# Attention's values with the turned probabilities as weights, and the gate weights folded into the values

**Profile.** How to read it: one execution, slowest core, us unless ns; L and a number is a source line. 1 busy time by engine, 2 the same in 40 slices (tenths; PEclk the granted TensorE clock), 3 DMA queues, 4 the chain that set the end, 5 groups by cost and what they waited for, 6 DMA issues and landing times.

```text
span 688.2 us, 12717 instructions
## 1 busy us (share of the span) xinstructions
PE 660.5 (96%) x4576; PEld 595.3 (87%) x4577; DVE 461.6 (67%) x1091; ACT 302.0 (44%) x704; POOL 288.3 (42%) x273
## 2 busy tenths in 40 slices
PE   5899999779999999999999999999999999999996
PEld 4677777669999999999889989988998899899885
DVE  4688888837888888759466556656654765566463
ACT  2778887336778766625133133313322331333120
POOL 4688778162222222134241453155225424531515
PEclk9899999899999999999999999999999999999999
DMA  6635506258787676611010110011012102110003
GB/s 206 236 111 182 182 23 204 100 168 266 239 259 250 227 235 224 207 62 31 30 39 24 62 62 31 31 62 62 25 37 62 36 27 62 61 31 1 1 0 139
DMA packets 30090, 73.98 MB, mean 107 GB/s; under 512 B 5584, under 2 KB 5584, under 8 KB 30032
## 3 DMA queue, kind: packets, MB, share of 16 engines
q1 hardware_dynamic: 28128, 66.84, 29.7%
q0 software_dynamic: 1584, 5.15, 2.1%
q10 hardware_dynamic: 320, 1.22, 0.6%
HBM read 65.64 MB, written 7.55 MB: 106 GB/s over the span
## 4 chain that ended last, share of the span: by engine, by line
PE 80%; DVE 4%; POOL 4%; issue 4%; DMA 3%; ACT 2%; SPq 0%; DVEq 0%; POOLq 0%; ACTq 0%
PE wide L1570 27%; PE bank L1540 16%; PE bank L1419 7%; PE wide L1540 6%; PE wide L1433 6%; PE bank L1421 3%; PE wide L1435 3%; POOL bias L571 3%; PE bank L1494 2%; DMA stages<-in_moe_w 2%; PE bank L1356 2%; PE bank L1340 2%; PE wide L1308 1%; PE wide L1494 1%; ACT probs L712 1%
## 5 line engine op out<-in xcount | busy, mean ns | idle before, releaser
L1260 DVE SCALAR_TENSOR_TENSOR acc<-wide,p,acc 128x512 f32<-128x512 f32 x135 | 101.3, 750 | 72.6 <-PE wide L1570 72.6
L571 POOL TENSOR_TENSOR bias<-cum_bc,cum_col 64x64 f32<-64x64 f32 (+4 forms) x80 | 63.5, 802 | 29.6 <-ACT probs L712 24.3
L640 POOL TENSOR_TENSOR wr1l<-stages,wr1h 128x1024 fp32r<-128x1024 f32 x8 | 19.2, 2403 | 103.4 <-ACT wr1h L789 103.4
L640 POOL TENSOR_TENSOR wr0l<-stages,wr0h 128x1024 fp32r<-128x1024 f32 x7 | 16.8, 2404 | 101.3 <-ACT wr0h L789 101.3
L1570 PE MATMUL wide<-wr0h,hT0l 128*128 128x512 f32 x144 | 56.1, 389 | 0.0
L1570 PE MATMUL wide<-wr0h,hT0h 128*128 128x512 f32 x144 | 56.1, 389 | 0.0
L1570 PE MATMUL wide<-wr1h,hT1h 128*128 128x512 f32 x144 | 56.1, 389 | 0.0
L1570 PE MATMUL wide<-wr1h,hT1l 128*128 128x512 f32 x144 | 56.0, 389 | 0.0
L1570 PE MATMUL wide<-wr0l,hT0h 128*128 128x512 f32 x144 | 56.0, 389 | 0.0
L1570 PE MATMUL wide<-wr1l,hT1h 128*128 128x512 f32 x144 | 56.0, 389 | 0.0
L952 DVE CUSTOM_DVE_ANT_0 bias<-wide,bias 64x64 f32<-64x64 f32 (+4 forms) x80 | 37.0, 485 | 20.8 <-PE wide L1313 13.1
(11 more groups left out here) (304 smaller groups left out, 2112.5 us busy)
## 6 DMA issues: line engine op xcount, KB each, us to landing
stages<-in_moe_w SPq DMA_DIRECT2D x96, 512.0 KB, 4.3
cum_bc<-cum_dram SPq DMA_DIRECT2D x6, 576.0 KB, 8.2
x_rows<-x_slots SPq DMA_DIRECT2D x7, 384.0 KB, 4.5
v_nat<-in_v SPq DMA_DIRECT2D x8, 320.0 KB, 3.0
q_raw<-in_q SPq DMA_DIRECT2D x8, 288.0 KB, 4.1
k_raw<-in_k SPq DMA_DIRECT2D x8, 288.0 KB, 4.8
cum_bc<-cum_dram ACTq DMA_DIRECT2D x2, 576.0 KB, 4.7
x_dram<-x_nat SPq DMA_DIRECT2D x1, 1024.0 KB, 5.8
```

Of the source, the lines that this page charges most:

```text
L571: g.tensor_tensor(bias[u % BIASES][0:R, 0:K], cum_bc[0:R, bass.ds((4 * odd + 2 * pl + hh) * S, K)], cum_col[0:R, i, bass.ds(it * 4 + (2 * ...
L640: g.tensor_tensor(wr[r % 2][1][:, W2AT:ROUND_W], stage[slot], wr[r % 2][0][:, W2AT:ROUND_W].bitcast(F32), ALU.subtract).then_inc(m["w2_lo" ...
L1260: ins = ve.scalar_tensor_tensor(out=acc[:, t, :], in0=y, scalar=p_, in1=acc[:, t, :], op0=ALU.mult, op1=ALU.add)
```

**Timings so far.**

| what | value |
|---|---|
| median of 3 runs | 691.26 us (689.08 to 693.23) |
| the profiled execution's own time | 690.1 us |
| its span | 688.2 us |
| TensorE busy in the span | 660.5 us (96%) |
| busy from 60 to 80 us: PE, DVE, ACT, POOL | 19.66, 16.58, 15.68, 15.93 us of 20 |
| granted TensorE clock from 40 to 120 us | 1.00 |
| values' matmul records (L1356) in the span | 480, 34.4 us busy, 279 ns mean |

**Task.**

```python
scores = scale * np.matmul(q, k.transpose(0, 1, 3, 2))
scores = np.where(causal, -1000000000.0, scores + np.minimum(bias, 0.0))
attn = np.exp(scores - np.max(scores, axis=-1, keepdims=True))
attn = attn / (np.sum(attn, axis=-1, keepdims=True) + 1e-09)
out = np.matmul(attn, v)
x = out.transpose(0, 2, 1, 3).reshape(B * S, H * D)
logits = x @ w_gate                        # 512 x 8; the row's expert is the argmax
...
out[mask] = gate_w[mask, None] * (np.maximum(xe @ w1[e], 0.0) @ w2[e])
...
out += p[:, e:e + 1] * (np.maximum(x @ w1[e], 0.0) @ w2[e])
```

**Patch.** The turned probabilities become the weights (128x128) of the values' matmul and the values move, 64 columns of a head with 8 columns of v times its gate weights beside them. The result has the rows on partitions, so the turn of the outputs and ScalarE's copy of them go. The products of v and the gate weights are made once for a pair: five matmuls with a turned copy of v as weights, which comes from DRAM by a load of its own, and one copy by ScalarE into the values' tile. VectorE normalises out of the values' bank.

```diff
-            v_nat = [sb(f"v_nat{i}", [P, NT, P], F32, a) for i in range(2)]
+            v_gate = [sb(f"v_gate{i}", [P, NT, 2, HEAD_W], F32, a) for i in range(2)]
+            v_raw = sb("v_raw", [P, NT * P], F32, a)
...
-            turn_gate = sb("turn_gate", [P, KD, OUTW], F32, a)
+            gate_w = sb("gate_w", [P, KD, 2 * E1], F32, a)
...
+            load_v_raw(0, 0, wait=False)
+            load_v_raw(0, 1)
             load_qk(1, 0)
...
-            def gather_out(it, u):
-                R = ROWS[unit(u)[1]]
-                act.wait_ge(m["values_ready"], it * PAIR_UNITS + (u + 1))
-                sc.activation(oT[u % 2][:, 0:R], bank[2 + u % 2][:, 0:R], ACT.Copy).then_inc(m["oT_ready"], 1)
+            def copy_vw(it, pl):
+                act.wait_ge(m["vw_ready"], it * 2 + (pl + 1))
+                act.wait_ge(v_loaded[pl], it * 16 + 16)
...
+                sc.activation(v_gate[pl][:, :, :, D:HEAD_W], vw_bank(pl).rearrange("p (i h e) -> p i h e", i=NT, h=2),
+                              ACT.Copy).then_inc(m["vw_copied"], 1)
...
             def step(it, n):
-                turn_u, out_u = age(it, n, 1), age(it, n, 3)
-                if out_u is not None:
-                    gather_out(it, out_u)
+                turn_u = age(it, n, 1)
+                if n < PAIR_UNITS and n % NT == 2:
+                    copy_vw(it, n // NT)
...
-                dve.wait_ge(m["out_turned"], it * PAIR_UNITS + (u + 1))
+                dve.wait_ge(m["values_ready"], it * PAIR_UNITS + (u + 1))
...
-            def turn_out(it, u):
...
-                te.matmul(bank[2 + u % 2][:, 0:OUTW], oT[u % 2][:, :],
-                          turn_gate[:, :, :].rearrange("p c w -> p (c w)")[:, bass.ds(own % 2 * (2 * OUTW) + pl * OUTW, OUTW)],
-                          start=True, stop=True, skip_group_check=True).then_inc(m["out_turned"], 1)
+            def gate_values(it, pl):
...
+                for j in range(NT):
+                    last = te.matmul(vw_bank(pl)[:, j * 2 * E1:(j + 1) * 2 * E1], v_raw[:, j * P:(j + 1) * P],
+                                     gate_w[:, :, :].rearrange("p c w -> p (c w)")[:, bass.ds(it % 2 * (4 * E1) + pl * 2 * E1, 2 * E1)],
+                                     start=True, stop=True, skip_group_check=True)
+                last.then_inc(m["vw_ready"], 1)
...
                 if i == 0:
-                    pe.wait_ge(v_loaded[pl], own * 16 + 16)
+                    pe.wait_ge(m["vw_copied"], own * 2 + (pl + 1))
...
-                for j in range(i + 1):
-                    for h_ in range(2):
-                        last = te.matmul(bank[2 + u % 2][h_ * D:(h_ + 1) * D, 0:R], v_nat[pl][:, j, h_ * D:(h_ + 1) * D],
-                                         pT[h_][u % 2][:, j * R:(j + 1) * R],
+                for h_ in range(2):
+                    for j in range(i + 1):
+                        last = te.matmul(bank[2 + u % 2][0:R, h_ * HEAD_W:(h_ + 1) * HEAD_W], pT[h_][u % 2][:, j * R:(j + 1) * R],
+                                         v_gate[pl][:, j, h_, :],
                                          start=(j == 0), stop=(j == i), skip_group_check=True)
                 last.then_inc(m["values_ready"], 1)
 
             def step(it, n):
-                turn_u, values_u, out_u = age(it, n, 1), age(it, n, 2), age(it, n, 3)
+                turn_u, values_u = age(it, n, 1), age(it, n, 2)
                 if n < PAIR_UNITS:
                     scores(it, n)
+                if n < PAIR_UNITS and n % NT == 2:
+                    gate_values(it, n // NT)
                 if turn_u is not None:
                     turn_probs(it, turn_u)
-                if out_u is not None:
-                    turn_out(it, out_u)
```

More of the change, by code:

```diff
@@ L58, with moe_chain_kernel @@
 ITERATIONS = BH // 4
-OUTW = P + 2 * E1
+HEAD_W = D + E1
+PAIR_W = 2 * HEAD_W
 SPLIT = S // 2
-def moe_chain_kernel(nc, q, k, v, s, wg, w1, w2, dp, u1, u2, out):
+def moe_chain_kernel(nc, q, k, v, v_turned, s, wg, w1, w2, dp, u1, u2, out):
     x_slots = nc.dram_tensor("x_slots", (SLOTS, XROW), F32, kind="Internal").ap()
@@ L116, in moe_chain_kernel @@
             pT = [[sb(f"pT{hh}{i}", [P, NT * P], F32, a) for i in range(2)] for hh in range(2)]
-            oT = [sb(f"oT{i}", [P, P], F32, a) for i in range(2)]
             sums = sb("sums", [P, BH * NT], F32, a)
@@ L176, in moe_chain_kernel @@
             qk_hi qk_lo bias_ready scores_ready max_ready exp_done turned_act turned_dve pT_act pT_dve
-            values_ready oT_ready out_turned sums_eps_ready inv_ready norm_done sums_cleared zeros_ready
+            values_ready vw_ready vw_copied gates_cleared sums_eps_ready inv_ready norm_done sums_cleared zeros_ready
             slots_zeroed wg_loaded r_step ex_done onehot_ready rank_ready route_ready scattered payload_in
@@ L189, in moe_chain_kernel @@
         v_loaded = [sem(f"v_loaded{i}") for i in range(2)]
+        v_raw_loaded = sem("v_raw_loaded")
         stage_full = [sem(f"stage_full{i}") for i in range(4)]
@@ L340, in age, with vw_bank @@
             return u if u < PAIR_UNITS else None
-        PADS = 2 * (1 + NT)
+        PADS = 2 * NT
+        VW_AT = 2 * PAIR_W
+        def vw_bank(pl):
+            return bank[2 + pl][:, VW_AT:VW_AT + NT * 2 * E1]
         def score_parts(i):
@@ L381, in load_v, with load_v_raw @@
                     sp.wait_ge(m["values_ready"], (it * 2 + pl - 1) * NT)
-                sp.dma_start(v_nat[pl][:, :, :].rearrange("p i d -> p (i d)"), v[it * 2 + pl, :, :]).then_inc(v_loaded[pl], 16)
+                sp.dma_start(v_gate[pl][:, :, :, :].rearrange("p i h d -> p (i h d)"), v[it * 2 + pl, :, :]).then_inc(v_loaded[pl], 16)
+            def load_v_raw(it, pl, wait=True):
+                if wait:
+                    sp.wait_ge(m["vw_ready"], it * 2 + pl)
+                sp.dma_start(v_raw[:, :], v_turned[it * 2 + pl, :, :]).then_inc(v_raw_loaded, 16)
             load_qk(0, 0, wait=False)
@@ L392, in _ @@
             load_v(0, 1, wait=False)
-            sp.wait_ge(m["consts"], 20)
+            sp.wait_ge(m["gates_cleared"], 1)
             for hh in range(2):
                 rows = slice(hh * D, hh * D + D)
-                sp.dma_start(turn_gate[rows, :, P + hh * E1:P + (hh + 1) * E1],
+                sp.dma_start(gate_w[rows, :, hh * E1:(hh + 1) * E1],
                              wg.rearrange("(c p) e -> p c e", p=P)[rows, :, :]).then_inc(m["wg_loaded"], 16)
+            load_v_raw(0, 0, wait=False)
+            load_v_raw(0, 1)
             load_qk(1, 0)
@@ L408, in load_iteration @@
                 load_qk(it, 1)
+                load_v_raw(it, 0)
                 load_v(it, 0)
@@ L411, in load_iteration @@
                     load_qk(it + 1, 0)
+                load_v_raw(it, 1)
                 load_v(it, 1)
@@ L508, in _ @@
             g = nc.gpsimd
+            g.memset(gate_w[:, :, :], 0.0).then_inc(m["gates_cleared"], 1)
             g.memset(zeros[:, :], 0.0).then_inc(m["zeros_ready"], 1)
@@ L515, in _ @@
             g.memset(mask[:, :], 0.0).then_inc(m["consts"], 1)
-            g.memset(turn_gate[:, :, :], 0.0).then_inc(m["consts"], 1)
-            pool.wait_ge(m["consts"], 7)
+            pool.wait_ge(m["consts"], 6)
             g.iota(slot_row[:, :], pattern=[[1, TOK]], base=1, channel_multiplier=0,
@@ L539, in _ @@
                             pattern=[[1, P]], channel_multiplier=-1).then_inc(m["consts"], 1)
-            g.affine_select(out=turn_gate[:, :, 0:P], in_=turn_gate[:, :, 0:P], compare_op=ALU.not_equal, fill=1.0, base=0,
-                            pattern=[[0, KD], [-1, P]], channel_multiplier=1).then_inc(m["consts"], 1)
             g.iota(thresholds[:, :, :], pattern=[[0, E1], [TOK, MAXT - 1]], base=TOK, channel_multiplier=0,
@@ L690, in _ @@
                           ACT.Copy).then_inc(m["cum_col_ready"], 1)
-            def gather_out(it, u):
-                R = ROWS[unit(u)[1]]
-                act.wait_ge(m["values_ready"], it * PAIR_UNITS + (u + 1))
-                sc.activation(oT[u % 2][:, 0:R], bank[2 + u % 2][:, 0:R], ACT.Copy).then_inc(m["oT_ready"], 1)
+            def copy_vw(it, pl):
+                act.wait_ge(m["vw_ready"], it * 2 + (pl + 1))
+                act.wait_ge(v_loaded[pl], it * 16 + 16)
+                if not isinstance(it, int):
+                    alone(act)
+                sc.activation(v_gate[pl][:, :, :, D:HEAD_W], vw_bank(pl).rearrange("p (i h e) -> p i h e", i=NT, h=2),
+                              ACT.Copy).then_inc(m["vw_copied"], 1)
             def copy_probs(it, u):
@@ L902, in _ @@
             for i in range(2):
-                ve.memset(oT[i][:, :], 0.0).then_inc(m["pads_zeroed"], 1)
                 for j in range(NT):
@@ L931, in normalise @@
                 R = ROWS[i]
-                dve.wait_ge(m["out_turned"], it * PAIR_UNITS + (u + 1))
+                dve.wait_ge(m["values_ready"], it * PAIR_UNITS + (u + 1))
                 dve.wait_ge(m["inv_ready"], it * PAIR_UNITS + (u + 1))
```

(35 more changed lines are left out.)

**Estimate beforehand.** TensorE was taken to bound the kernel where the change acts: 26 + 9 - 15 = 20 us more work, 3 us back through gaps and drain, so 691 + 17 = 708 us, between 698 and 716.

**Effect.** The edit cost 2.2% of the run time.

| | before | after |
|---|---|---|
| median | 691.92 us of 4 runs (689.08 to 693.23) | 705.60 us of 4 runs (704.91 to 709.28) |
| the profiled execution's own time | 690.1 us | 704.9 us |
| its span | 688.2 us | 703.1 us |
| mean granted TensorE clock | 0.989 | 0.989 |
| TensorE busy from 60 to 80 us, of 20 | 19.66 | 19.96 |

The ratio is 1.0221 with a 95% interval of 1.0191 to 1.0252: slower by 2.2%. The longer attention stage (15.4 us) accounts for the whole difference of the spans (14.9 us); what follows it has not grown.

The account below looks back on a forecast made before the run.

Parts of the forecast that it names:

- the wide load that sets the pace while the moving side is short: Values' matmuls: 128x128 weight loads start 110 ns apart, so shrinking the moving side from 128 to 72 columns cannot be used.
- 49 ns between loads and 53 ns between matmuls: Values' matmuls before the change, 128x64 weights: spacing from 20 loads in 1.07 us and 16 matmul records in 1.09 us.
- The values' matmuls cost 26 us more: Values' matmuls on TensorE: 480 records go from 53 to about 108 ns, 26 us more.
- the load sets the pace at 192 moving columns: Score groups: two start 0.11 us apart although 448 columns need only 0.20, taken as showing that the load sets the pace.
- The gate matmuls cost 9 us: Added on TensorE: eight groups of five gate matmuls, 80 records at about 108 ns, 9 us.
- The turns give back 15 us: Removed from TensorE's queue: 40 turns of the outputs at 0.34 to 0.43 us, 14 to 17 us, say 15.
- 0.3 us per pair goes into gaps: Each pair of heads: about 0.3 us of the added TensorE work goes into gaps already there.
- The drain at the end loses a turn and a copy, about 1 us: Drain at the end: one turn and one copy go, about 1 us; with the gaps 3 us back.
- If the loads hide and 72 columns set the pace, 684 us: Rival for values' matmuls: 60 ns a record, values 3 us more, gates 4, turns give back 15; faster had 0.09.

**Why the prediction was right.**

Forecast were 708 us, 698 to 716, and slower with a chance of 0.87. Measured were 705.6 us, slower by 2.2%.

The main cause is the load of the values' weights. With the turned probabilities as f32 weights of 128x128, each load within a block starts 0.112 us behind the one ahead of it, and the matmul records follow at that pace, 480 in all. With blocks of v as weights of 128x64 a record started every 0.055 us in the mean. The prediction named this step, the wide load that sets the pace while the moving side is short, and three runs show it. With only 8 columns moving in the later key blocks the pace did not improve (1.78 against 1.83 us for 16 records at full clock). With 120 columns in all of them it did not suffer (2.43 against 2.38 us for 20). With weights of 64 columns everywhere a record started every 0.0625 us or less, and the kernel took 692.2 us where the one before took 689.9 beside it, although 76 records stood in a pair instead of 60.

What the prediction did not see is why the pace before was 0.055 us. Its 49 ns between loads and 53 ns between matmuls are means. Loads and matmuls started two at a time, 7 ns apart, with the two heads' results in different halves of the partitions (with weights of 64 columns everywhere, only records in different halves start 6 ns apart, and those in one half 0.0625 us), and every two took 0.109 us for their 128 moving columns. There the moving side set the pace, not the load: the first loads of such a block start 0.055 us apart from two to two, the later ones 0.109. The change lost this overlap: of the 0.057 us that a record grew, about 0.0075 is the lost overlap less what 72 moving columns in place of 128 give back (one by one, records with narrow weights and 72 columns start 0.0625 us apart), and 0.05 is the wide load. That split is an estimate from the three paces. The forecast's sum needed only the means, so this cost it nothing.

The loads in numbers, by the starts, for plain f32 weights at full clock: 0.112 us apart for 128 columns (the block from 66.57 us in the kernel after), and 0.055 us for 64 where nothing else held the second load (71.45 and 71.50 us there). The load's own record lasts 189 ns in the mean after and 136 ns before. At a granted clock of 0.50 the group of ten gate records, with 128 weight columns each, took 2.13 us in place of 1.09, 0.21 us a record.

Point by point:

- "The values' matmuls cost 26 us more." Right in cause, 2 us too large: a pair's five blocks went from 3.93 to 6.90 us, eight pairs make 23.8 us. The pace before was taken without the edges of the blocks. That the load sets the pace at 192 moving columns rests on the 0.11 us of the earlier trace rows; the 0.20 us for 448 columns is from start to start of the second and third row here, in the kernel before:

```profile
77.22 0.47 PE L1308 MATMUL wide<-kT0h,qT0h 64*128 64x448 f32 x2
77.53 0.36 PE L1308 MATMUL wide<-kT0h,qT0l 64*128 64x448 f32 x2
77.73 0.36 PE L1308 MATMUL wide<-kT0l,qT0h 64*128 64x448 f32 x2
```

Scaled to 192 columns that is 0.09 us, an estimate, while the loads of the groups with 192 columns start 0.106 us apart.

- "The gate matmuls cost 9 us." Right: measured 8 x 1.09 = 8.7 us. With each group doubled a full-clock pair grew by 1.1 us, so nothing hides them. Their copy by ScalarE was left out of the sum: the values' block of 4 waits about 0.25 us in each pair until it is done (it starts at 71.48 us, the copy ended at 71.34).
- "The turns give back 15 us." Five turns were 1.86 us of a pair, 14.9 us in all. Their price alone was smaller than their length: doubled in the kernel before, they added 1.2 us of TensorE work to a pair and only 0.6 us to its time.
- "0.3 us per pair goes into gaps." A pair's TensorE work grew by 2.97 + 1.09 - 1.86 = 2.20 us and its time by 1.91 us, so 0.29 us, the size forecast, in part by luck. The gaps before were about 0.6 us a pair, as the doubled turns show, and the new wait for the copy of the gate products takes 0.25 us of what they give back.
- "The drain at the end loses a turn and a copy, about 1 us." Right. From the last block of 16 to the last normalisation it was 4.66 us and is 4.55 us, although the two blocks there grew by 1.95 us and only 0.9 us of turns went. The other 1.2 us are waits: TensorE stood twice for 0.47 us until ScalarE had copied the output, and now goes from the one block straight into the other.

The two turns of the drain before, each with TensorE's idle time ahead of it:

```profile
127.39 0.48 PE L1323 MATMUL bank<-turn_gate,oT 128*128 128x144 f32 x2 [0.47 <-ACT oT L696]
...
129.59 0.48 PE L1323 MATMUL bank<-turn_gate,oT 128*128 128x144 f32 x2 [0.47 <-ACT oT L696]
```

The blocks of 16 and 20 in the drain after, one row:

```profile
141.36 4.14 PE L1380 MATMUL bank<-v_gate,pT 128*128 128x72 f32 x36
```

- The start was not in the sum. TensorE was idle for 4.30 us ahead of the first gate group, until its DMA had landed, and the group takes 2.13 us at a granted clock of 0.50, where the later ones take 1.09 us at 1.00. The first large transposes start 2.8 us later than before (21.87 against 19.09), and at the first block of 16 the kernel is 1.9 us behind (31.95 against 30.06). At full clock the gate group (1.09 us), the slower blocks of 4, 8 and 12 (1.05 us together) and three missing turns (0.34 us each) would make 1.1 us of that; the other 0.8 us are an estimate of what the start cost. Together: 1.9 + 7 x 1.95 - 0.1 = 15.4 us, the growth of the stage.
- "If the loads hide and 72 columns set the pace, 684 us." Its 60 ns a record is near what narrow weights showed (0.0625 us), and what the 0.109 us for 128 columns make when scaled to 72 (0.061 us, an estimate), but with 128-wide weights the loads are the slower side. Even with narrow weights everywhere, the kernel came only level with the one before.

**What to carry to other kernels.**

Choosing which operand of a matmul is the weight is choosing which side pays by width. A plain f32 matmul leaves two records (480 for 240 matmuls); in this case each cost the larger of the load (0.055 us for 64 weight columns, 0.112 us for 128, at full clock) and the moving side (0.0625 us for 72 columns, 0.103 for 120, 0.109 for 128). Count so, and take the narrow operand as weights where the moving side is short. Up to the 120 columns tried here, a 128-wide load was the slower of the two. Two matmuls with 64-wide weights whose results go to different halves of the partitions shared one such time where they stood side by side in the queue (starts 7 ns apart, 0.109 us for the two): that is how the kernel before had 128 moving columns at 0.055 us a record. Read single starts, not only means, before you say which side sets a pace. Saving a turn did not pay here, since it turned a 64-wide weight into a 128-wide one in every matmul of the inner loop: 0.34 us were saved once a unit, 0.22 us were added for each head pair and key block. Do not mix weight widths within a short row of matmuls without timing it (1.18 us for a block of 8 in place of 0.94).

**What the runs showed of the hardware that was not expected.**

- TensorE was busy without a gap and was still granted half its clock. With 8 columns moving in 320 records the granted clock stood at 0.50 for about half of a pair (its mean was 0.74 from 53.77 to 73.73 us), the mean of the run was 0.929, and the kernel took 742.8 us, 37 us more than with 72 columns. With only 40 f32 matmuls of 16 columns added (the gate groups doubled) about 8 of 17 us were lost this way. So matmuls with fewer moving columns made the whole stage slower. The records show no gap (TensorE was busy for 19.96 of the 19.96 us of that pair), and the clock fell all the same.
- Changing from 128x128 to 128x64 weights and back inside a block cost about 0.24 us more than the narrow weights saved in a block of 8 records (1.18 against 0.94 us). So narrow weights in 320 records won 1.6 us at most (1.0209 against 1.0221 times the kernel before), and in all of them 13 us.
- Narrow f32 loads hide behind the matmul ahead of them although the results of both go to the same half of the partitions: with weights of 64 columns everywhere such records start 0.0625 us apart, and their loads too, where a load of 0.055 us and 72 moving columns one behind the other would need about twice that, by the sum of the two paces. Where their results go to different halves, two f32 matmuls start 6 to 7 ns apart, loads included, and every two took 0.109 us with 128 moving columns in the kernel before.
